# Moving the combine-weight transposes into the last expert layer, mix in two column halves, and a first pair ordered by weights

**Trace summary.** One profiled execution on the slowest core, in us unless ns is written; L12 is line 12 of the kernel. 1 busy time (PEld: TensorE's weight loads), 2 busy tenths in 40 slices (PEclk: granted clock), 3 DMA queues, 4 the chain that ended last, 5 costly groups with the idle time before them and its releaser, 6 DMA issues.

```text
span 512.9 us, 12775 instructions
## 1 busy us (share of the span) xinstructions
PE 488.4 (95%) x4573; PEld 399.3 (78%) x4573; DVE 363.5 (71%) x1024; ACT 346.5 (68%) x758; POOL 94.8 (18%) x223
## 2 busy tenths in 40 slices
PE   2999999999999998689999999999999999999997
PEld 1767766776666642324789999999999999999996
DVE  6687786787787671305998987787776877858783
ACT  2788887887888610005998977777677777777740
POOL 1455544545445303400000000000000000000000
PEclk9999999999999999799999999999999999999999
DMA  7699889884565699996001011010100101011011
GB/s 288 242 359 360 332 300 326 327 320 140 177 199 173 210 346 411 385 386 245 0 1 43 0 43 42 1 41 0 41 21 20 41 0 41 0 41 41 0 42 42
DMA packets 24587, 77.24 MB, mean 151 GB/s; under 512 B 2400, under 2 KB 2400, under 8 KB 22112
## 3 DMA queue, kind: packets, MB, share of 16 engines
q1 hardware_dynamic: 19536, 60.95, 32.7%
q10 hardware_dynamic: 5008, 15.73, 8.3%
HBM read 70.39 MB, written 6.29 MB: 150 GB/s over the span
## 4 chain that ended last, share of the span: by engine, by line
PE 83%; DVE 6%; ACT 4%; issue 2%; POOL 2%; DMA 1%; ACTq 0%; DVEq 0%; POOLq 0%
PE bank L1551 14%; PE bank L1552 14%; PE bank L1553 14%; PE bank L1232 7%; PE bank L1220 4%; PE bank L1523 4%; PE bank L1247 4%; ACT probs L974 3%; PE bank L1457 3%; PE bank L1477 3%; PE bank L1252 2%; PE bank L1282 2%; POOL probs L435 2%; PE bank L1272 2%; PE bank L1215 2%
## 5 line engine op out<-in xcount | busy, mean ns | idle before, releaser
L974 ACT ACTIVATE probs<-probs,nmax 128x232 f32<-128x232 f32 (+1 forms) x192 | 88.6, 463 | 33.4 <-DVE nmax L525 33.4
L435 POOL TENSOR_SCALAR probs<-probs,rden 128x232 f32<-128x232 f32 (+1 forms) x192 | 82.8, 452 | 91.9 <-DVE rden L534 91.9
L1551 PE MATMUL bank<-t_hi,s_hi 128*128 128x256 f32 x352 | 98.7, 280 | 0.0
L1552 PE MATMUL bank<-t_lo,s_hi 128*128 128x256 f32 x352 | 98.6, 280 | 0.0
L1553 PE MATMUL bank<-t_hi,s_lo 128*128 128x256 f32 x352 | 98.5, 280 | 0.0
L525 DVE CUSTOM_DVE_ANT_0 probs<-bank,bias 128x232 f32<-128x232 f32 (+1 forms) x192 | 61.7, 378 | 25.2 <-PE bank L1220 21.8
L1097 ACT ACTIVATE g_s<-bank 128x1024 f32<-128x1024 f32 x48 | 49.0, 1023 | 30.5 <-PE bank L1523 30.5
L1126 ACT ACTIVATE s_hi<-s 128x512 fp32r<-128x512 f32 x88 | 55.1, 627 | 19.1 <-DVE s L908 14.6
L1551 PEld LDWEIGHTS bank<-t_hi,s_hi 128*128 128x128 f32 x352 | 66.5, 189 | 0.0
L1552 PEld LDWEIGHTS bank<-t_lo,s_hi 128*128 128x128 f32 x352 | 66.4, 189 | 0.0
L1553 PEld LDWEIGHTS bank<-t_hi,s_lo 128*128 128x128 f32 x352 | 66.4, 189 | 0.0
(11 more groups left out here) (189 smaller groups left out, 997.0 us busy)
## 6 DMA issues: line engine op xcount, KB each, us to landing
qkv_s<-qkv_dram SPq DMA_DIRECT2D x15, 1028.0 KB, 7.5
qkv_s<-qkv_dram SPq DMA_DIRECT2D x16, 704.0 KB, 5.0
w_s<-w_dram ACTq DMA_DIRECT2D x5, 2048.0 KB, 9.7
w_s<-w_dram SPq DMA_DIRECT2D x15, 512.0 KB, 8.6
out_dram<-o_stage SPq DMA_DIRECT2D x24, 256.0 KB, 2.0
w_a<-w_dram SPq DMA_DIRECT2D x9, 512.0 KB, 8.2
wo_raw<-w_out_dram SPq DMA_DIRECT2D x4, 1024.0 KB, 13.4
w_pre<-w_dram ACTq DMA_DIRECT2D x1, 2048.0 KB, 13.0
```

What stands on the lines that cost most here:

```text
L435: last = pool.tensor_scalar(probs[:, v % 2, m, a, 0:w], probs[:, v % 2, m, a, 0:w], rden[:, v % 2, m, a:a + 1], 1.0, ALU.mult, ALU.mult)
L974: act.activation(probs[:, v % 2, m, a, 0:w], probs[:, v % 2, m, a, 0:w], ACT.Exp, bias=nmax[:, v % 2, m, a:a + 1], scale=-1.0, accum_out=d ...
L1551: pe.matmul(OUT[n], hi, W_HI[n](at_f), start=(c == 0 and f == 0 and n in (0, 2, 4, 5)), stop=False, skip_group_check=True)
L1552: pe.matmul(OUT[n], hi, W_LO[n](at_f), start=False, stop=False, skip_group_check=True)
```

**Starting point.**

- median of three runs: 514.47 us
- profiled execution, time / span: 514.65 / 512.9 us
- TensorE busy: 488.4 us (95%)
- VectorE busy: 363.5 us (71%)
- ScalarE busy: 346.5 us (68%)
- mean granted clock: 0.993
- group 1: l1 / ht / l2 start: 213.37 / 222.90 / 224.54 us
- mix starts: 234.62 us
- first hidden product starts: 241.79 us
- first grouped pair starts: 271.76 us

**Computes.**

```python
# attention: B=4, H=8, S=768, head 64; keys: 8 global, or the last 96
a = softmax(scores + bias over kept keys);  x = (a @ v) -> [3072, 512]
# soft mixture: 8 experts x 4 slots = 32 slots, F = 1024
logits = x @ phi                                  # [3072, 32]
slot_input = softmax(logits, axis=0).T @ x        # [32, 512]
for e in range(8):
    slot_out[4e:4e+4] = relu(slot_input[4e:4e+4] @ w1[e]) @ w2[e]
y = softmax(logits, axis=1) @ slot_out            # "combine weights" @ slots
# feed-forward, d_ff = 2048
h = y @ w_in;  g = relu(h) ** 2;  out = g @ w_out # [3072, 512]
```

**Patch.** The transposes of the combine weights (parts_0 to parts_3, and VectorE's copies comb_t_0 to comb_t_3) move from behind expert group 0 into l2 of group 1, one batch before each second block f. Two loads of w2 for expert 7 are requested earlier. The product with w_in is made in two halves of 256 columns in two banks, each with its own mix_gh and mix_gl, and the spread products m0 to m3 take the halves in turn. In the first pair (`plain`) the loop over products goes through both token halves (t) for one group of w_out blocks (u) before the next group; the splits, the combinations of w_out and their order on VectorE and ScalarE follow that. Idle products that write a bank nobody reads change their number and their bank. The diff, cut to its core:

```diff
         o_stage = at(REG_C, "o_stage", [P, 4, D])
-        mix_gh = at(REG_C, "mix_gh", [P, 512], F32R, start=32768 + 8192)
-        mix_gl = at(REG_C, "mix_gl", [P, 512], F32R)
+        mix_gh = nc.alloc_sbuf_tensor_at("mix_gh", [P, 2, CH], F32R, offset=REG_A + 12288)
+        mix_gl = nc.alloc_sbuf_tensor_at("mix_gl", [P, 2, CH], F32R, offset=REG_A + 14336)
...
+        MADE = (1, 3, 2, 4)
         W2_PARTS = ((0, 2), (2, 4), (4, 6), (6, 7), (7, 8))
...
                     sp.dma_start(w1_s[j][:, c, :], w1_v[4 + j, :, c, :]).then_inc(w1_part[c], 16)
+            def load_w2_part(part, js):
+                blocks = slice(*W2_PARTS[part])
+                for j in js:
+                    sp.dma_start(w2_of(1, j)[:, blocks, :], w2_v[4 + j, :, blocks, :]).then_inc(w2_part[part], 16)
+
+            for part in range(2):
+                load_w2_part(part, (3,))
             sp.wait_ge(mid_pe, pe_at["l2_0"])
-            for part, blocks in enumerate(slice(*ends) for ends in W2_PARTS):
-                for j in range(4):
-                    sp.dma_start(w2_of(1, j)[:, blocks, :], w2_v[4 + j, :, blocks, :]).then_inc(w2_part[part], 16)
+            for part in range(len(W2_PARTS)):
+                load_w2_part(part, range(3 if part < 2 else 4))
...
                 mark(last, f"h_t_{g}")
+                if g == 1:
+
+                    for b in range(BATCH):
+                        pe(f"parts_{b}")
+                        own(dve.tensor_copy(comb_t[:, b * SEQ:b * SEQ + 4 * P], bank[0][:, :]), S2)
+                        mark(dve.tensor_copy(comb_t[:, b * SEQ + 4 * P:(b + 1) * SEQ], bank[1][:, 0:SEQ - 4 * P]), f"comb_t_{b}")
                 pe(f"l2_{g}")
...
                                      bank[7][:, :].rearrange("p (c j r) -> p c j r", c=DC, j=4)[:, :, :, 0:SPE]), f"so_t_{g}")
-                if g == 0:
-
-                    for b in range(BATCH):
-                        pe(f"parts_{b}")
-                        own(dve.tensor_copy(comb_t[:, b * SEQ:b * SEQ + 4 * P], bank[0][:, :]), S2)
-                        mark(dve.tensor_copy(comb_t[:, b * SEQ + 4 * P:(b + 1) * SEQ], bank[1][:, 0:SEQ - 4 * P]), f"comb_t_{b}")
...
                     elif j == 1:
-                        dve.wait_ge(wo_in[2 + c], 16)
-                        dve.wait_ge(t_made, 4 * c + 1)
+                        dve.wait_ge(t_made, 4 * c + MADE[0])
                         dve.tensor_tensor(t_32[1][:, fs, :], blk(2 + c, 1), t_32[0][:, fs, :], ALU.subtract).then_inc(t_made, 1)
                     elif j == 2:
+                        dve.wait_ge(wo_in[2 + c], 16)
                         dve.tensor_tensor(t_32[2][:, fs, :], blk(2 + c, 1), blk(c, 1), ALU.subtract).then_inc(t_made, 1)
                     else:
-                        dve.wait_ge(t_made, 4 * c + 3)
+                        dve.wait_ge(t_made, 4 * c + MADE[1])
                         dve.tensor_tensor(t_32[3][:, fs, :], t_32[1][:, fs, :], blk(2 + c, 0), ALU.subtract).then_inc(t_made, 1)
-            def wo_low(c, u, f0=0, f1=GF):
+            def wo_low(c, u):
                 n = 2 * u + c
-                fs = slice(4 * n + f0, 4 * n + f1)
-                if u == 0:
-                    dve.wait_ge(t_made, 4 * c + 4)
+                fs = slice(4 * n, 4 * n + 4)
+                dve.wait_ge(t_made, 4 * c + MADE[(2, 3)[u]])
                 dve.wait_ge(wo_hi_done, 2 * c + u + 1)
...
-            combine(0, (0, 1))
-            pe("mix")
-            dve.wait_ge(mid_act, act_at["mix_gh"])
-            mark(dve.tensor_tensor(mix_gl[:, :], bank[0][:, :], mix_gh[:, :].bitcast(F32), ALU.subtract), "mix_gl")
+            def mix_low(h):
+                pe(f"mix_{h}")
+                dve.wait_ge(mid_act, act_at[f"mix_gh_{h}"])
+                mark(dve.tensor_tensor(mix_gl[:, h, :], bank[2 * h][:, 0:CH], mix_gh[:, h, :].bitcast(F32), ALU.subtract), f"mix_gl_{h}")
+
+            combine(0, (0,))
+            mix_low(0)
             combine(0, (2,))
-            copy_mix(1)
-            combine(0, (3,))
+            mix_low(1)
...
-                high(c, u + 1)
+                high(c, 2 * u + 1)
                 dve.tensor_tensor(a_lo[:, u, :, :], g_s[c][:, u, :, 0:P], a_hi[:, u, :, :].bitcast(F32), ALU.subtract)\
...
-            def plain_low_second(c):
-                high(c, 6)
-                dve.tensor_tensor(s_lo[:, 0:2, :, :], g_s[c][:, :, :, P:CH], s_hi[:, 0:2, :, :].bitcast(F32), ALU.subtract)\
-                    .then_inc(lo_done, 4)
+            def plain_low_second(c, u):
+                high(c, (2, 6)[u])
+                dve.tensor_tensor(s_lo[:, u, :, :], g_s[c][:, u, :, P:CH], s_hi[:, u, :, :].bitcast(F32), ALU.subtract)\
+                    .then_inc(lo_done, (1, 3)[u])
...
             def plain_output(t):
-                dve.wait_ge(product_done, (9, 14)[t])
+                dve.wait_ge(product_done, (10, 14)[t])
                 dve.sem_inc(waits_over, 1)
...
-            wo_low(0, 0, 0, GF // 2)
+            wo_low(0, 0)
+            copy_mix(1)
+            combine(0, (1,))
             plain_low(0, 0)
-            wo_low(0, 0, GF // 2, GF)
+            plain_low_second(0, 0)
+            combine(0, (3,))
+            wo_low(0, 1)
             copy_mix(3)
-            wo_low(0, 1)
             plain_low(0, 1)
-            plain_low_second(0)
-            combine(1, range(4))
-            for u in range(2):
-                wo_low(1, u)
-                plain_low(1, u)
-            plain_low_second(1)
+            plain_low_second(0, 1)
+            combine(1, (0, 2))
+            wo_low(1, 0)
+            combine(1, (1,))
+            plain_low(1, 0)
+            plain_low_second(1, 0)
+            combine(1, (3,))
+            wo_low(1, 1)
+            plain_low(1, 1)
+            plain_low_second(1, 1)
             t_low(0)
...
                 for j in js:
-                    act.wait_ge(t_made, 4 * c + j + 1)
+                    act.wait_ge(t_made, 4 * c + MADE[j])
                     act.activation(t_hi[j][:, fs, :], t_32[j][:, fs, :], ACT.Copy).then_inc(t_hi_done, 1)
...
             wo_high(0)
-            wo_high(2)
-            act.wait_ge(mid_pe, pe_at["mix"])
-            mark(act.activation(mix_gh[:, :], bank[0][:, :], ACT.Copy), "mix_gh")
+            for h in range(2):
+                act.wait_ge(mid_pe, pe_at[f"mix_{h}"])
+                mark(act.activation(mix_gh[:, h, :], bank[2 * h][:, 0:CH], ACT.Copy), f"mix_gh_{h}")
             for n in (0, 2):
...
                     act.sem_inc(waits_act, 1)
-                    act.wait_ge(product_done, u + 1)
+                    act.wait_ge(product_done, 2 * u + 1)
                 act.activation(a_hi[:, u, :, :], g_s[c][:, u, :, 0:P], ACT.Copy).then_inc(hi_done, 1)
-            def plain_high_second(c):
+            def plain_high_second(c, u):
                 if c == 1:
-                    act.wait_ge(product_done, 7)
-                act.activation(s_hi[:, 0:2, :, :], g_s[c][:, :, :, P:CH], ACT.Copy).then_inc(hi_done, 4)
-
-            def blocks_high(G, c):
-                act.wait_ge(product_done, G * 7 - 5)
+                    act.wait_ge(product_done, (2, 7)[u])
+                act.activation(s_hi[:, u, :, :], g_s[c][:, u, :, P:CH], ACT.Copy).then_inc(hi_done, (1, 3)[u])
+
+            def blocks_high(G, c, plain=False):
+                act.wait_ge(product_done, G * 7 - (4 if plain else 5))
                 act.sem_inc(waits_act, 1)
...
-            for u in range(2):
-                plain_high(0, u)
-            plain_high_second(0)
-            t_high(0, (0, 1))
+            plain_high(0, 0)
+            plain_high_second(0, 0)
+            wo_high(2)
+            plain_high(0, 1)
+            plain_high_second(0, 1)
             wo_high(1)
             plain_high(1, 0)
+            plain_high_second(1, 0)
             wo_high(3)
+            t_high(0, (0,))
             plain_high(1, 1)
-            plain_high_second(1)
-            t_high(0, (2, 3))
+            plain_high_second(1, 1)
+            t_high(0, (1, 2, 3))
             for u in range(2):
...
                 square(2, 0, u)
-            blocks_high(2, 0)
+            blocks_high(2, 0, True)
             t_high(1, (0,))
...
+            def parts(b):
+
+                pe.wait_ge(parts_ready, b + 1)
+                if b > 0:
+                    dve(f"comb_t_{b - 1}")
+                for t in range(TILES):
+                    part = comb_parts[:, b % 2, t, :, :].rearrange("p r s -> p (r s)").bitcast(F32)
+                    last = pe.transpose(bank[t // 4][:, (t % 4) * P:(t % 4 + 1) * P], part, ident[:, :])
+                mark(last, f"parts_{b}")
+
             for g in range(2):
...
-                dve(f"h_t_{g}")
                 for f in range(FEC):
+                    if g == 1 and f % 2 == 0:
+                        parts(f // 2)
+                    if f == 0:
+                        dve(f"h_t_{g}")
                     for j in range(4):
...
```

(70 more changed lines are left out.)

**Effect.** Run time stayed within half a per cent, down by 0.34%.

The changed kernel takes 512.43 us (median of 20 runs, 511.36 to 514.51) against 514.38 us for the kernel before, measured beside it (20 runs, 513.39 to 516.13). The ratio is 0.9966 with a 95% interval of 0.9955 to 0.9977, which is 1.75 us faster (1.2 to 2.3).

What follows compares the result with a forecast made beforehand. Up to the first grouped pair it took TensorE's order of work, the weight stream, then full VectorE and ScalarE as bounds, afterwards TensorE. It gave 514.5 - 3.2 = 511.3 us, range 508.8 to 513.9, without itemizing the 3.2.

Steps and rivals of the forecast that it cites:

- The layers start about 10 us earlier, but only 2 us of that remain: Group 1's second layer could start about 10 us earlier, but waits for w2 until about 230 us; 2 us remain.
- The holes in TensorE may bring the half clock back: While the moved layer waits for weights, idle holes may return the clock to half, taking back 1 to 2 us.
- The halves of mix save 1.5 to 2 us: Two halves of mix overlap the copies of mix_gh and mix_gl with products, saving some 1.5 to 2 us.
- In the first pair one wait of TensorE goes, but VectorE and ScalarE stay the bound: First pair: TensorE's 1.05 us wait at 250.56 us goes; VectorE and ScalarE, busy throughout 260 to 268 us, still limit.
- The grouped pairs start 2 to 4 us earlier, and nothing changes after: Grouped pairs start 2 to 4 us before 271.76 us; after that TensorE is the bound and nothing changes.
- The strongest way to the other side: Layer starves for w2, half clock stays through mix, ScalarE delays the pairs: 3 us lost, 517.5 us; slower given 0.05.

**Why the prediction was right, with its gains put too high.**

The main cause of the small gain is the stream of w2 weights. Moving the transposes let the second layer of expert group 1 start 8.7 us earlier (215.83 instead of 224.54 us), and TensorE then waited for the parts of w2, the last at 230.54 us. With three of the four w2 loads of that group left out (experts 4 to 6 then use weights that are already there) the change is worth 8.1 us (506.53 against 514.61 us for the kernel before without the same loads); with the real stream 1.95 us (512.43 against 514.38). Leaving out the loads in the kernel before gave nothing (ratio 0.9997), so it was the change that turned a hidden stream into the bound. What is left of the gain comes from the second layer's earlier end (mix starts 1.25 us earlier) and from mix in two halves (1.37 us).

Point by point:

- *Forecast 511.3 us, range 508.8 to 513.9; measured 512.43.* Inside the range, and faster as forecast. The forecast gain was 3.2 us, the measured one 1.75 us by the ratio, a little over half. The gain is 0.34%: the band that the prediction held likeliest, faster by over 0.5% (0.60), did not come, and the one within 0.5% (0.35) did.
- *The layers start about 10 us earlier, but only 2 us of that remain, because the DMA engines are full.* The mechanism was right: DMA share 1.05 before and after, and ScalarE's wait for w_out over at 233.30 us against 233.01. The second layer started 8.7 us earlier, not 10, as it already waits for its first part of w2; with the stream short it was 10.1 us, of which the moved transposes, now inside that layer, leave 7.4 for mix. The size of what remains was off. The last w2 part was estimated at about 230 us and landed at 230.54; the last block behind it was given 0.7 us and takes 1.04 us. So the second layer ended at 231.58 instead of 230.7 us, and mix started 1.25 us earlier (233.37 against 234.62), not 2. Some 0.3 us of this miss may be the profiled execution's own, in which the stretch ahead of the moved transposes started 0.33 us later than in that of before.
- *The holes in TensorE may bring the half clock back and cost 1 to 2 us.* In the profiled execution they did not: 1.00 throughout the waits. In the profiled execution of the kernel with the moved transposes alone they did: 16 products behind a wait for w2 took 2.89 us instead of 1.83, with a mean clock of 0.70. Of the 20 timed executions of the changed kernel, the 8 with a mean clock of 1.00 have a median of 512.05 us, the 11 with 0.997 or less one of 513.02 us. So I estimate that the clock takes about 0.4 us of the gain in the median (512.43 against 512.05); where it fell in these executions no trace shows. With the stream short TensorE waits for no weights there, and all 4 executions have a clock of 1.00 and lie within 0.17 us. The Trainium skill, page "TensorE: Matmul & The Clock Gate", section "Part 1: The HAM clock gate", says that the clock follows how busy the engine has been recently and that the same kernel differs between runs in it; the spread of these 20 executions agrees.
- *The halves of mix save 1.5 to 2 us.* From the start of mix to the first hidden product it is 5.80 instead of 7.17 us: 1.37. With mix in one piece and the rest of the change the kernel took 514.10 us, so the halves carry about 1.2 us. That is more than the 0.6 to 0.7 us of the move by the ratios, but the intervals overlap.
- *In the first pair one wait of TensorE goes, but VectorE and ScalarE stay the bound.* The wait of 1.05 us went and one of 1.31 us for ScalarE came. From the first hidden product to the grouped pairs it is 30.28 us instead of 29.97: the pair's new order loses 0.3 us against before, with the halves and, at 30.27 us, with mix in one piece. With the halves it is still the better one in the trace: with the old order it is 30.63 us, and that kernel took 512.92 us, which the intervals do not part from 512.43. There ScalarE rounds a w_out block (1.92 us, from 238.58) just ahead of the first relu, which then starts at 240.39 us instead of 239.85; how much of the 0.35 us this placing makes, and how much the old order itself, was not separated.
- *The grouped pairs start 2 to 4 us earlier, and nothing changes after.* 2.31 us (269.45 against 271.76), at the low end, and the span fell by 2.3. The parts add up: 1.25 and 1.37 gained, 0.31 lost. The prediction's own terms, 2 and 1.5 to 2 us with 1 to 2 off if the half clock came, bracket its 3.2 us, but it does not say how much of the clock is in that number.
- *The strongest way to the other side: starved for w2, half clock through mix, ScalarE delaying the pairs, 517.5 us.* The starving came and, as told above, a lower clock in part of the executions, but they took back a part of what the earlier start had won and no more; what ScalarE delayed is inside the 0.31 us that the pair lost. The slowest of 20 runs took 514.51 us.

The step that failed is thus a size, not a mechanism: 2 us for the earlier start were 1.25 in the profiled execution, and, with the clock, 0.6 to 0.7 in the medians (514.01 us for the move alone, ratio 0.9989; 513.53 us without it, ratio 0.998 against 0.9966).

**What to carry to other kernels.**

Before taking work off an engine's path, look at what runs under it: if the DMA engines are full until the stage that starts earlier has its last weights, the time of that landing, plus the work behind it, is the new start, whatever was removed. Leave out a part of the loads in both kernels to see which of the two is bound. A short serial chain between engines (product, copy, subtraction, product) is worth cutting into halves even where it is only 7 us long, where everything behind it shifts by the full amount, as it did here (5.80 instead of 7.17 us, and 514.10 us without the halves against 512.43).

**What the runs showed of the hardware.**

The 16 DMA engines held 386 to 388 GB/s from 212 to 236 us with a share of 1.05, whatever TensorE did; the page "DMA: Bandwidth & Descriptors" of the Trainium skill, section "Specifications", has about 358 GB/s for one core's share of the memory, and this core, with no other core in this program, measured above it.

Waiting made no sure fall of the clock. With TensorE busy for 2.43, 2.73, 2.51 and 2.80 of 4 us in the four stretches from 212 to 228 us the clock was 1.00 in the changed kernel's profiled execution; in the kernel that had the moved transposes alone, with 2.36, 2.73 and 2.17 of 4 us in the first three of them, it was 0.70 in the fourth, a mean of stretches at 2.4 and at 1.2 GHz. The kernel before, with TensorE busy for 3.43 us in the 8 us from 204 to 212, in which its three waits for the copies of VectorE were 1.33 us each, ran at 0.50, the lower of the two levels, in 212 to 216 us. The stretches of 220 to 228 us of the changed kernel, and below them those of 204 to 212 us of the kernel before (us busy and instructions of TensorE, its weight loads, VectorE, ScalarE, GpSimd; then granted clock, DMA share, GB/s):

```profile
220.00:224.00 4.00, 2.51 (x22) 0.85 (x14) 1.12 (x2) 0.00 (x0) 1.22 (x3) 1.00 1.05 388
224.00:228.00 4.00, 2.80 (x26) 1.06 (x30) 0.06 (x1) 0.00 (x0) 0.00 (x0) 1.00 1.05 386
```

```profile
204.00:208.00 4.00, 2.10 (x16) 1.71 (x16) 1.86 (x4) 0.00 (x0) 1.96 (x4) 1.00 1.04 381
208.00:212.00 4.00, 1.33 (x8) 0.93 (x8) 2.23 (x4) 0.00 (x0) 3.20 (x7) 0.73 1.03 388
```
